# Prologue with transposes, scores and values in one run, the weight quarters behind them, in 15 steps

## The edit

TensorE's step i becomes turn(i-2), scores(i), values(i-3), and all quarters behind them; transposes and values come one step later than before. VectorE normalises group i-1 in step i instead of group i, takes low_pt(i-2) and low_x(i-4), and low_x comes first in the step. ScalarE's order follows. The prologue has 15 steps instead of 14; steps 0 and 1 have five quarters, the others three or four. The load of the first values moves behind two loads of w_last, a weight block and the next queries and keys, and in later steps queries and keys go ahead of values.

```diff
--- before.py
+++ after.py
@@ -115,7 +115,7 @@
 
 
 
-PRE_STEPS = GROUPS + 2
+PRE_STEPS = GROUPS + 3
 STORE_LAG = 4
 WC_BLOCKS = [(c, h) for h in range(2) for c in range(BANKS)] + [(c, h) for c in range(BANKS, CF) for h in range(2)]
 WC_QUARTERS = [(p, k) for p in range(2 * CF) for k in range(4)]
@@ -125,7 +125,9 @@
 
     if i < -1:
         return 0
-    return 4 + (len(WC_QUARTERS) - 4) * (i + 1) // PRE_STEPS
+    if i < 2:
+        return 4 + 5 * (i + 1)
+    return 14 + (len(WC_QUARTERS) - 14) * (i - 1) // (PRE_STEPS - 2)
 
 
 def blocks_by(i):
@@ -151,10 +153,10 @@
     if i >= PRE_STEPS:
         return []
     if i < 0:
-        return [("ring", 0), ("m", 0), ("qk", 0), ("m", 1), ("v", 0), ("m", 2), ("m", 3), ("ring", 1), ("qk", 1)]
+        return [("ring", 0), ("m", 0), ("qk", 0), ("m", 1), ("m", 2), ("m", 3), ("ring", 1), ("qk", 1), ("v", 0)]
     w_out2 = {1: (4, 5, 6, 7)}.get(i, ())
     ring = [("ring", p) for p in range(blocks_by(i - 1) if i else 2, blocks_by(i))]
-    attn = [x for x in (("v", i + 1), ("qk", i + 2)) if x[1] < GROUPS]
+    attn = [x for x in (("qk", i + 2), ("v", i + 1)) if x[1] < GROUPS]
     return [*ring[:1], *attn, *(("m", k) for k in w_out2), *ring[1:]]
 
 
@@ -416,8 +418,8 @@
                                    qk_hi[:, t, QCOLS:QCOLS + KCOLS].bitcast(F32), ALU.subtract).then_inc(k_lo_made, 1)
 
             for i in range(-1, PRE_STEPS):
-                if 0 <= i < GROUPS:
-                    low_v(0, i)
+                if 1 <= i <= GROUPS:
+                    low_v(0, i - 1)
                 for kind, x in pre_items(i):
                     if kind == "qk":
                         low_k(0, x)
@@ -568,16 +570,17 @@
                                   ALU.subtract).then_inc(rest_c_lo_made, 1)
 
             for i in range(PRE_STEPS):
+                if 4 <= i:
+                    low_x(0, i - 4)
                 if i < GROUPS:
                     mask_and_max(0, i)
-                if 2 <= i:
-                    low_x(0, i - 2)
+                if 2 <= i < GROUPS + 2:
+                    low_pt(0, i - 2)
                 if 1 <= i <= GROUPS:
-                    low_pt(0, i - 1)
+                    normalise(0, i - 1)
                 for s in range(splits_by(i - 1), splits_by(i)):
                     high_first(s)
-                if i < GROUPS:
-                    normalise(0, i)
+            low_x(0, GROUPS - 1)
 
             for n in range(B * SLOTS + 2):
                 b, stage, i = ended_at(n - 1) or (None, None, None)
@@ -755,16 +758,15 @@
                         high_qk(0, x)
 
             first_qk(-1)
-            high_v(0, 0)
             for i in range(PRE_STEPS + 1):
-                if 2 <= i < PRE_STEPS:
-                    high_x(0, i - 2)
+                if 2 <= i < GROUPS + 2:
+                    high_pt(0, i - 2)
                 for c in chunks_done(i - 1):
                     copy_wc(c)
-                if 1 <= i < GROUPS:
-                    high_v(0, i)
+                if 3 <= i < PRE_STEPS:
+                    high_x(0, i - 3)
                 if 1 <= i <= GROUPS:
-                    high_pt(0, i - 1)
+                    high_v(0, i - 1)
                 if i < GROUPS:
                     exp(0, i)
                 first_qk(i)
@@ -913,16 +915,13 @@
             for p, k in WC_QUARTERS[:quarters_by(-1)]:
                 wc_quarter(p, k)
             for i in range(PRE_STEPS):
-                quarters = WC_QUARTERS[quarters_by(i - 1):quarters_by(i)]
-                if 2 <= i:
-                    values(0, i - 2)
+                if 2 <= i < GROUPS + 2:
+                    turn(0, i - 2)
                 if i < GROUPS:
                     scores(0, i)
-                for p, k in quarters[:2]:
-                    wc_quarter(p, k)
-                if 1 <= i <= GROUPS:
-                    turn(0, i - 1)
-                for p, k in quarters[2:]:
+                if 3 <= i:
+                    values(0, i - 3)
+                for p, k in WC_QUARTERS[quarters_by(i - 1):quarters_by(i)]:
                     wc_quarter(p, k)
 
             for n in range(B * SLOTS):
```

## The computation

```
scores = q @ k.T / sqrt(64), masked to the window (plain 32, or 32 positions at distance 4)
x = softmax(scores) @ v                      # (4, 8, 576, 64) -> (2304, 512)
h = x @ w_in;  g = max(0.01 * h, h);  x1 = g @ w_out       # 512 -> 2048 -> 512
a = x1 @ w1;   b = x1 @ w2;           out = (a * b @ w3) @ w_last   # 512 -> 1024 -> 1024 -> 512
```

## The kernel as it stood

| what | before |
|---|---|
| time, median of 3 runs | 847.31 us (847.13 to 847.67) |
| the profiled execution, time and span | 846.32 us, 844.4 us |
| TensorE busy, share of the span | 827.8 us, 98% |
| granted TensorE clock | 1.00 in every stretch |
| TensorE in the prologue, waits for m_raw by DMA | 5.4 us in 2 waits |
| VectorE in the prologue, mean of one: L479, L482, L485 | 0.68, 0.69, 0.68 us |
| VectorE, mean of one: pt_lo L499 | 0.56 us |
| VectorE, mean of one: L490, L492, L494 | 0.28, 0.17, 0.87 us |
| VectorE, mean of one plain x_lo piece (two in a group) L506 | 0.35 us |
| VectorE L479 idle before it, for scores | 13.5 us in all, 12.6 of them before the first |

### One profiled run, no edit

One profiled execution on the slowest core, in us unless ns is written; L12 is line 12 of the kernel. 1 busy time (PEld: TensorE's weight loads), 2 busy tenths in 40 slices (PEclk: granted clock), 3 DMA queues, 4 the chain that ended last, 5 costly groups with the idle time before them and its releaser, 6 DMA issues.

```text
span 844.4 us, 12098 instructions
## 1 busy us (share of the span) xinstructions
PE 827.8 (98%) x4160; PEld 677.6 (80%) x4160; DVE 538.5 (64%) x964; ACT 349.5 (41%) x969; POOL 480.3 (57%) x384
## 2 busy tenths in 40 slices
PE   7999999999999999999999999999999999999998
PEld 3555887888888878888888788888888888888887
DVE  2888578768963687788735877798378831145620
ACT  3785445455632454456424444555244400022211
POOL 5654666767764658777746777777433443233310
PEclk9999999999999999999999999999999999999999
DMA  9872653554343444445344444543522222212001
GB/s 235 245 205 83 200 151 105 151 151 133 102 138 113 141 127 129 139 136 139 109 127 125 128 135 138 151 128 100 150 63 63 63 71 68 63 50 76 1 19 57
DMA packets 59004, 99.36 MB, mean 118 GB/s; under 512 B 8768, under 2 KB 19008, under 8 KB 58944
## 3 DMA queue, kind: packets, MB, share of 16 engines
q1 hardware_dynamic: 54528, 93.87, 40.1%
q10 hardware_dynamic: 4416, 4.72, 1.6%
HBM read 91.75 MB, written 6.82 MB: 117 GB/s over the span
## 4 chain that ended last, share of the span: by engine, by line
PE 84%; DVE 9%; ACT 3%; issue 2%; POOL 1%; DMA 1%; SPq 0%; ACTq 0%; DVEq 0%; POOLq 0%
PE unit_ps L886 64%; PE score_ps L909 5%; PE unit_ps L848 3%; PE o_ps L835 3%; PE o_ps L909 2%; PE turn_ps L909 2%; PE score_ps L814 2%; ACT probs L645 2%; PE turn_ps L822 2%; DVE probs L482 1%; DVE stats L485 1%; DVE probs L479 1%; DVE probs L494 1%; DVE stats L490 1%; ACT qk_hi L624 1%
## 5 line engine op out<-in xcount | busy, mean ns | idle before, releaser
L397 POOL TENSOR_TENSOR w_lo<-w_raw,w_hi 128x512 fp32r<-128x512 f32 x224 | 322.9, 1452 | 213.1 <-DVE w_hi L465 201.9
L886 PE MATMUL unit_ps<-x_hi,w_hi 128*128 128x512 f32 x512 | 200.9, 392 | 0.0
L886 PE MATMUL unit_ps<-x_lo,w_hi 128*128 128x512 f32 x512 | 200.2, 391 | 0.0
L886 PE MATMUL unit_ps<-x_hi,w_lo 128*128 128x512 f32 x512 | 199.4, 389 | 0.0
L886 PE MATMUL unit_ps<-g_hi,w_hi 128*128 128x512 f32 x384 | 151.5, 395 | 0.0
L886 PE MATMUL unit_ps<-g_lo,w_hi 128*128 128x512 f32 x384 | 150.5, 392 | 0.0
L886 PE MATMUL unit_ps<-g_hi,w_lo 128*128 128x512 f32 x384 | 149.6, 390 | 0.0
L465 DVE CAST w_hi<-w_raw 128x512 fp32r<-128x512 f32 x218 | 115.2, 542 | 36.7 <-PE unit_ps L886 14.0
L415 POOL TENSOR_TENSOR qk_hi<-qk_raw,qk_hi 128x448 fp32r<-128x448 f32 x48 | 60.3, 1257 | 111.0 <-ACT qk_hi L624 111.0
L886 PEld LDWEIGHTS unit_ps<-x_hi,w_lo 128*128 128x128 f32 x512 | 96.2, 188 | 20.7
L886 PEld LDWEIGHTS unit_ps<-x_hi,w_hi 128*128 128x128 f32 x512 | 96.3, 188 | 18.5 <-issue 0.2
(11 more groups left out here) (105 smaller groups left out, 1234.2 us busy)
## 6 DMA issues: line engine op xcount, KB each, us to landing
w_raw<-w SPq DMA_DIRECT2D x80, 256.0 KB, 2.8
qk_raw<-attn_qk SPq DMA_DIRECT2D x96, 208.0 KB, 4.0
w_raw<-w_in SPq DMA_DIRECT2D x64, 256.0 KB, 2.7
w_raw<-w_out SPq DMA_DIRECT2D x64, 256.0 KB, 2.6
w_raw<-w_c SPq DMA_DIRECT2D x32, 256.0 KB, 2.6
v_raw<-attn_v SPq DMA_DIRECT2D x48, 128.0 KB, 3.7
out_t<-tmp ACTq DMA_DIRECT2D x16, 256.0 KB, 3.1
m_raw<-w_last SPq DMA_DIRECT2D x8, 256.0 KB, 8.0
```

The costliest lines, as they stand in the source:

```text
L397: pool.tensor_tensor(w_lo[:, slot, :], w_raw[:, raw_slot, :], w_hi[:, slot, :].bitcast(F32), ALU.subtract).then_inc(w_lo_made, 1)
L886: last = pe.matmul(unit_ps[u % BANKS][:], w[:, s % RING, cols], m[:, k0 + k, 0:MAIN], start=first and k == 0 and n == 0, stop=final and k ...
```

## A guess before measuring

TensorE was taken to bound nearly every prologue step. About 4 us of waits and 0.4 from earlier w_last loads gained, some 1.9 given back and 0.4 still waiting: net about 2 us less, 845.3 us, between 843.4 and 848.2.

## On the chip

Run time stayed within half a per cent, up by 0.32%.

| | before | after |
|---|---|---|
| time, median of 13 runs each | 847.31 us (846.54 to 847.90) | 849.73 us (848.31 to 853.24) |
| ratio to before | | 1.0032, 95% interval 1.0021 to 1.0043 |
| profiled execution, time and span | 846.32, 844.4 us | 849.34, 847.4 us |
| first scores, start in the trace | 11.55 us | 10.64 us |
| first weight block, start in the trace | 84.76 us | 87.75 us |

The change makes the kernel about 0.3% slower, 2.4 us by the medians. All of it is lost in the prologue: the first weight block starts 3.0 us later, and the span is 3.0 us longer.

A forecast was written before the change was run, and what follows sets the result against it.

The forecast's parts named there:

- The prologue is the only place, and TensorE's work there is the same: First 85 us: the change acts only there; TensorE's work stays 72.5 us, and what is saved there stays saved.
- VectorE's step is near 4.7 us, TensorE's 4.9, so TensorE bounds nearly every step: Prologue steps: VectorE needs near 4.7 us, TensorE with four quarters 4.9, so TensorE sets nearly every step.
- normalising 1.3 at most: VectorE's prologue step: normalising one group takes at most 1.3 us of the step's 4.7.
- About 4 us of waits behind the start are gained, some 2.3 given back: Prologue after the start: about 4 us of TensorE's waits go; 1.9 return in two steps, 0.4 in group 1's scores.
- The loads were taken into account only at the start: Prologue start: loads make about 3.5 of TensorE's 7.6 us idle; no load wait is priced in later steps.
- Step 2 and step 8 give back some 1.9 us: Steps with three quarters: TensorE needs 3.4 and 4.1 us against VectorE's 4.7, together losing some 1.9 us.
- 0.4 us from the earlier loads of w_last: Prologue start: loading w_last earlier gains 0.4 us.
- The way to the slower side: one o_ps, and the exponentials slip; steps of 5.3 us, 850 us: Prologue: values wait for low_x, high_pt for values, exponentials slip; 5.3 us steps, kernel near 850; slower at all 0.18.

## Looking back

### Why the prediction was wrong

Forecast were 845.3 us, 2 us less than before; measured were 849.73, 2.4 us more. The main cause: the change made VectorE, not TensorE, set the steps of the prologue. It put the transposes and scores of TensorE between VectorE's normalising of one group and its masking of another, and at the same time moved the normalising under GpSimd's splits (the low parts of the queries and of the values, the latter called v_lo), which stretch it. Nine steps took 47.96 us, 5.33 each, where TensorE alone needs 4.9 in a step with four quarters (eight of the nine). With v_lo held back until the normalising was done, the first casts of weights moved behind low_x and six buffers for the values instead of three, the same nine steps took 44.3 us and the kernel 846.27 us instead of 849.73. From the first scores to the first weight block these three edits took 5.0 us (77.1 to 72.1): 3.6 in the nine steps, 1.2 in the last ones, 0.2 in the first. That takes back all of the loss; in the profiles none of it was in the weight blocks behind the prologue.

- *The prologue is the only place, and TensorE's work there is the same.* Right. The span grew by 3.0 us and the first weight block started 3.0 us later.
- *VectorE's step is near 4.7 us, TensorE's 4.9, so TensorE bounds nearly every step.* This step of the argument failed, by the size of one term. The unstretched round (from normalising through transposes and scores back to masking) is nearly right: with normalising at its plain length a step that VectorE bounded took 4.67 us. But "normalising 1.3 at most" was a mean over the old order, where most groups normalised in 1.1 us and a few, mostly at the ends, were stretched. In the new order the three normalising instructions took 1.50 to 2.05 us from first to last in steps 3 to 8. With v_lo held back, the steps with four quarters and clear of late loads were 4.9 to 5.1 us; with a third buffer of the probabilities and scores ahead of the transposes, which takes both out of the round, steps 3 and 4 were 4.99 and 4.94 us in spite of the stretch. So the stretch counts because the round has no slack.
- *About 4 us of waits behind the start are gained, some 2.3 given back.* So TensorE's idle time behind the first scores was to fall from about 4.1 to 2.3 us. It rose to 8.0 us: 77.1 us from the first scores to the first weight block, less the 69.1 us of work that stand there. With the three edits it was 3.1.
- *The loads were taken into account only at the start.* A term was missing. v_lo a step later, and behind a mask that GpSimd builds, holds up the load of v5 by 7 us (25.8 to 32.9), weight blocks bunch behind it, and the keys of group 7, which leave no later than before, land late; the step there took 5.95 us. Alone this costs little, since six buffers for the values by themselves gave 850.10 us, no gain. It decides once the steps are shorter: with v_lo held back and the casts moved the kernel took 848.68 us, and with six buffers besides 846.27. Part of that last gain is TensorE's clock, which fell behind the wait for the late keys: of the ten runs without the six buffers, the four with a mean granted clock of 1.000 took 846.70 to 847.76 us.
- *Step 2 and step 8 give back some 1.9 us.* Near: TensorE waited 1.11 us behind step 2 and 0.85 behind step 8.
- *The last steps.* Not priced. Values waited 0.38 and 0.80 us for low_x behind the casts of weights; with only the casts moved the kernel took 848.68 us, 1.05 less, a difference within the noise of the times, but the stretch from step 12 to the first weight block fell from 14.37 to 12.99 us.
- *0.4 us from the earlier loads of w_last.* Not borne out. In the profiled execution the first scores started 0.9 us earlier than before (10.64 against 11.55), but in the six others with the same order of loads at 11.9 to 12.6. The start varies by more than the forecast gain, and there is one profile of before; what the order of the loads does to it stays open.
- *The way to the slower side: one o_ps, and the exponentials slip; steps of 5.3 us, 850 us.* The time and the length of a step came out, but by luck, since the mechanism was mostly another: values waited for low_x in the last steps only. ScalarE's high_pt did wait for values (1.37 us in step 4), but normalising never waited for exponentials (0.0 us idle before L492); the other steps waited for normalising.

Even with all three edits the new order did not reach the forecast 845.3 us: at 846.27 its ratio to before is 0.9993 (0.9983 to 1.0002), not told apart from no change. Its profile has 3.1 us of idle time where the forecast left 2.3, and its first scores started at 11.86 us, no earlier than before.

### What to carry to other kernels

When an order of work is shifted by a step, price each instruction by the neighbours that it gets, not by its mean in the old order: a loop that is 5% under the bound (4.67 us against 4.9) has no room for a stretch of 0.4 us or more. Follow also what the shifted results release: a split that comes a step later frees a load buffer later, the loads behind that one in the queue wait with it, and what then leaves in one burst makes the next load land late (here up to 6.5 us from issue instead of 4.2). And with several limits close together, taking one away can show nothing in the time: holding GpSimd's v_lo back alone (849.52 us) and six value buffers alone (850.10) looked like no help, and only the steps in the trace told that each had freed something.

### What the runs showed of the hardware

Beside a GpSimd split VectorE's smallest operation paid most for its size: the addition on 96x4 elements that opens the normalising took 0.72 us instead of 0.16, and the 96x512 multiplication that ends it, with both inputs in SBUF, up to 1.35 instead of 0.69. The masking, with one input from PSUM, kept its 0.69 beside the same kind of split (at 37.48 us, beside GpSimd's k_lo from 36.87 to 38.02).

TensorE's clock fell from 2.4 to 1.2 GHz (granted 0.50) in two profiles with GpSimd's v_lo held back, behind waits of 1.89 and 1.62 us for the late keys and the small transposes, scores and value products that follow, and stayed there for some 3 to 4 us; eight matmuls of quarters then took 4.74 us instead of 3.62 in one of them. In the profile of the changed kernel, where the longest wait in the steps was 1.11 us, and in that with a third buffer of the probabilities, where it was 1.28, it stayed at 1.00.
